# Attention scores and masks made two tiles at a time, two banks for the spread factor, and token stores issued by ScalarE

**Profiler page.** The page is one execution under the profiler, slowest core; times in us unless marked ns, Lnnn a source line. Parts: engine busy times, 40 slices in busy tenths (PEclk is TensorE's granted clock), DMA queues, the critical chain, the costliest instruction groups (busy, mean ns, idle before and its releaser), DMA issues. The chain is left out here.

```text
span 972.5 us, 14634 instructions
## 1 busy us (share of the span) xinstructions
PE 960.3 (99%) x5497; PEld 854.1 (88%) x5497; DVE 527.9 (54%) x1548; ACT 287.0 (30%) x682; POOL 53.9 (6%) x86
## 2 busy tenths in 40 slices
PE   9999999999999999999999899999999999999998
PEld 6778798999999999999898799899999999999997
DVE  5888788766679433536838828737214512222221
ACT  6888641111123222123224222212113311111111
POOL 0011000000000000103104004011000000000000
PEclk9999999999999999999999999999999999999999
DMA  9960032202306420431716704523235503311300
GB/s 258 286 175 12 2 109 82 82 1 82 125 32 184 165 98 1 147 98 49 238 44 197 231 1 123 174 62 117 79 124 162 145 18 98 98 49 49 98 33 33
DMA packets 83928, 101.16 MB, mean 104 GB/s; under 512 B 27761, under 2 KB 50769, under 8 KB 83858
## 3 DMA queue, kind: packets, MB, share of 16 engines
q1 hardware_dynamic: 80370, 90.46, 30.7%
q0 software_dynamic: 3200, 9.45, 3.3%
q10 hardware_dynamic: 288, 0.31, 0.1%
HBM read 67.17 MB, written 33.03 MB: 103 GB/s over the span
## 5 line engine op out<-in xcount | busy, mean ns | idle before, releaser
L807 DVE SCALAR_TENSOR_TENSOR hl<-pair_bank,hh 128x384 fp32r<-128x384 f32 x192 | 106.5, 555 | 368.4 <-ACT hh L570 367.8
L570 ACT ACTIVATE hh<-pair_bank 128x384 fp32r<-128x384 f32 x192 | 94.3, 491 | 586.6 <-PE pair_bank L1237 586.6
L1235 PE MATMUL pair_bank<-uh,w1h 128*128 128x384 f32 x768 | 260.8, 340 | 5.3 <-DVE ul L802 5.3
L1237 PE MATMUL pair_bank<-uh,w1l 128*128 128x384 f32 x768 | 259.3, 338 | 0.0
L1236 PE MATMUL pair_bank<-ul,w1h 128*128 128x384 f32 x768 | 258.3, 336 | 0.0
L1259 PE MATMUL bank<-w2h,hl 128*128 128x512 f32 x576 | 227.9, 396 | 0.0
L1258 PE MATMUL bank<-w2l,hh 128*128 128x512 f32 x576 | 227.5, 395 | 0.0
L1257 PE MATMUL bank<-w2h,hh 128*128 128x512 f32 x576 | 225.9, 392 | 1.2 <-DVE hl L807 0.9
L1235 PEld LDWEIGHTS pair_bank<-uh,w1h 128*128 128x128 f32 x768 | 144.6, 188 | 15.0 <-DVE ul L802 6.5
L1236 PEld LDWEIGHTS pair_bank<-ul,w1h 128*128 128x128 f32 x768 | 144.5, 188 | 7.2
L1237 PEld LDWEIGHTS pair_bank<-uh,w1l 128*128 128x128 f32 x768 | 144.3, 188 | 0.0
(11 more groups left out here) (112 smaller groups left out, 717.2 us busy)
## 6 DMA issues: line engine op xcount, KB each, us to landing
wraw<-w SPq DMA_DIRECT2D x64, 256.0 KB, 3.4
half<-res SPq DMA_DIRECT2D x36, 256.0 KB, 2.1
res<-half SPq DMA_DIRECT2D x12, 768.0 KB, 6.1
u_in<-un_t SPq DMA_DIRECT2D x48, 192.0 KB, 4.2
u_t<-acts SPq DMA_DIRECT2D x4, 1152.0 KB, 5.3
u_in<-u_t SPq DMA_DIRECT2D x6, 768.0 KB, 5.6
mixed<-res SPq DMA_DIRECT2D x18, 256.0 KB, 2.3
x<-mixed POOLq DMA_DIRECT2D x24, 192.0 KB, 5.3
```

Source lines behind the costliest of these rows:

```text
L570: nc.scalar.activation(hh[:, s % 2, :], hid_bank[s % 2][:, 0:GT], ACT.Relu).then_inc(s_hh, 1)
L807: nc.vector.scalar_tensor_tensor(hl[:, s % 2, :], hid_bank[s % 2][:, 0:GT], 0.0, hh[:, s % 2, :].bitcast(f32), ALU.max, ALU.subtract).then ...
L1235: mm(dst, w1h[:, f, c, :], uh[i][:, c, :], start=(c == 0), stop=False)
L1237: ins = mm(dst, w1l[:, f, c, :], uh[i][:, c, :], start=False, stop=(c == CT - 1))
```

**Starting point.**

| what | us |
|---|---|
| time, median of 3 | 974.46 |
| profiled execution: its time | 974.3 |
| its span | 972.5 |
| TensorE matmuls busy | 960.3 (99%) |
| VectorE busy | 527.9 (54%) |
| ScalarE busy | 287.0 (30%) |
| GpSimd busy | 53.9 (6%) |

**Computes.**

```python
# attention: heads 0-3 see the last 32 keys, heads 4-7 the keys of equal position modulo 32
scores = scale * np.matmul(q, k.transpose(0, 1, 3, 2))
mask_local = (rel >= 0) & (rel < 32)
mask_strided = (rel >= 0) & (pos[None, :] % 32 == pos[:, None] % 32)
attn = softmax(np.where(masks, scores, -1e9))
x = np.matmul(attn, v)                                  # then heads side by side: (4, 576, 512)

# first layer: a factor of rank 32 along the tokens
h = x.transpose(0, 2, 1) @ U @ V
u = x + h.transpose(0, 2, 1)
x = u + np.maximum(u @ w_ch1, 0.0) @ w_ch2

# second layer: Fourier mixing along tokens and channels, then a normalisation
u = x + np.real(np.fft.fft(np.fft.fft(x, axis=1), axis=2))
un = (u - mean(u)) / np.sqrt(var(u) + 1e-06)
out = u + np.maximum(un @ w_ch1, 0.0) @ w_ch2
```

**Modification.** In attention, the scores of tiles g and g+1 are made together when g is even, side by side in the two banks of pair_bank (the second tile 256 columns further on), and VectorE masks both in that step, after one wait for both. The additions of the spread factor, which stood one in a step, are made two at a time in the odd steps; for the first three batches the odd chunks of the spread go to the bank that only the warm-up matmuls used, so that TensorE waits for the addition before the last and not for the last. In the Fourier stage, the stores of normalised tokens move from SyncE's program to ScalarE's, each a step later than before (14 and 15 steps after the batch's start), and the number of blocks transposed in the first of the two steps is 3, 3, 5 and 4 for the four batches in place of 4.

```diff
--- before.py
+++ after.py
@@ -59,6 +59,7 @@
 TURNED_FIRST = (4, 8, 12, 16, 20, 28, 36, 48)
 TURNED = (6, 12, 18, 24, 30, 36, 42, 48)
 BEGIN = [PASS_STEPS + at for at in (18, 32, 46, 59)]
+TURN_FIRST = (3, 3, 5, 4)
 SIDE = 11
 
 
@@ -209,6 +210,10 @@
         bank = [pair_bank[:, i, :] for i in range(2)]
         bank += [ctx.enter_context(nc.psum_tensor(f"bank{i}", [P, 512], f32)) for i in range(2, 8)]
         g_bank, xt_bank, o_bank, h_bank, pt_bank = bank[3:]
+
+        def spread_bank(mb, i):
+            return bank[2] if mb < BATCH - 1 and i % 2 else h_bank
+
         hid_bank, out_bank, side_bank = (bank[0], bank[1]), (bank[2], bank[5], bank[7]), (bank[4], bank[3], bank[6])
 
         def sem(name):
@@ -358,12 +363,6 @@
                     sp.dma_start(dcs_raw[r0:r1].rearrange("p t c -> p (t c)"), dft_s[r0:r1]).then_inc(s_sraw, 16)
                 sp.dma_start(dcc_raw[:].rearrange("p t c -> p (t c)"), dft_c).then_inc(s_craw, 16)
 
-            def keep_un(b, i):
-
-                n = 2 * GROUPS * b + i
-                sp.wait_ge(s_tun, n + 1)
-                sp.dma_start(un_t[n], blocks[i]).then_inc(s_unst[i // 2], 16)
-
             def weights_step(s):
 
                 q, j = (s + FP) // PASS_STEPS, (s + FP) % PASS_STEPS
@@ -375,16 +374,6 @@
                 for i in pieces_at(j - 1) if j else ():
                     if i + RING < PP:
                         load_piece(PP * q + i + RING)
-
-            def dft_step(s):
-                for b in range(BATCH):
-                    o = s - BEGIN[b]
-                    if o == 13:
-                        for i in range(4):
-                            keep_un(b, i)
-                    if o == 14:
-                        keep_un(b, 4)
-                        keep_un(b, 5)
 
             load_first()
             load_v(0, 0)
@@ -413,7 +402,6 @@
                     keep_u1(group - 1)
                 if s == PASS_STEPS + 1:
                     load_tables()
-                dft_step(s)
                 if f == 2 and NG <= group + 1 < GROUPS_ALL:
                     load_u(group + 1)
                 if f == 3 and NG <= group + 1 < GROUPS_ALL:
@@ -618,6 +606,12 @@
 
                 act.wait_ge(s_var, b + 1)
                 nc.scalar.activation(lnw[:, 1, :], lnw[:, 0, :], ACT.Sqrt).then_inc(s_sd, 1)
+
+            def keep_un(b, i):
+
+                n = 2 * GROUPS * b + i
+                act.wait_ge(s_tun, n + 1)
+                nc.scalar.dma_start(un_t[n], blocks[i]).then_inc(s_unst[i // 2], 16)
 
             def normalise_second(b, t):
 
@@ -649,6 +643,12 @@
                         root(b)
                         for t in range(GROUPS):
                             normalise_second(b, t)
+                    if o == 14:
+                        for i in range(TURN_FIRST[b]):
+                            keep_un(b, i)
+                    if o == 15:
+                        for i in range(TURN_FIRST[b], 2 * GROUPS):
+                            keep_un(b, i)
 
             nc.scalar.dma_start(masks_sb[:], masks).then_inc(s_const, 16)
             nc.scalar.dma_start(consts[:], eye).then_inc(s_const, 16)
@@ -732,11 +732,11 @@
 
                 g, r, k = NQ * b + n, rows_of(n), keys_of(n)
                 kind = 2 if n >= NL else int(n > 0)
-                dve.wait_ge(s_scores, g + 1)
+                dve.wait_ge(s_scores, g + 2 - g % 2)
                 if g >= 4:
                     dve.wait_ge(s_pt, g - 3)
                 for i in range(HG):
-                    c = k * (i % 2)
+                    c = 2 * P * (g % 2) + k * (i % 2)
                     ins = nc.vector.tensor_tensor_reduce(
                         out=probs[0:r, g % 4, k * i:k * i + k], in0=pair_bank[0:r, i // 2, c:c + k],
                         in1=masks_sb[0:r, kind, 0:k], scale=-SCALE, scalar=3.0e38, op0=ALU.add, op1=ALU.min,
@@ -766,14 +766,14 @@
                 c = i // 2
                 dve.wait_ge(s_h, CH * mb + i + 1)
                 dve.wait_ge(s_xt_sb, NQ * mb + (NL if c < 2 else NQ))
-                x = xt[c // 2][:, c % 2, :]
+                x, h = xt[c // 2][:, c % 2, :], spread_bank(mb, i)
                 if i % 2 == 0:
-                    nc.vector.tensor_tensor(acts[:, c, mb, 0:HALF], h_bank[:, 0:HALF], x[:, 0:HALF],
+                    nc.vector.tensor_tensor(acts[:, c, mb, 0:HALF], h[:, 0:HALF], x[:, 0:HALF],
                                             ALU.add).then_inc(s_u, 1)
                 else:
-                    nc.vector.tensor_tensor(acts[:, c, mb, HALF:HALF + 1], h_bank[:, 0:1],
+                    nc.vector.tensor_tensor(acts[:, c, mb, HALF:HALF + 1], h[:, 0:1],
                                             x[:, HALF:HALF + 1], ALU.add)
-                    nc.vector.tensor_tensor(acts[:, c, mb, HALF + 1:SEQ], h_bank[:, 1:HALF],
+                    nc.vector.tensor_tensor(acts[:, c, mb, HALF + 1:SEQ], h[:, 1:HALF],
                                             x[:, SEQ - 1:HALF:-1], ALU.add).then_inc(s_u, 1)
 
             def dve_step(n, b, cur, prev):
@@ -787,12 +787,15 @@
                     take_parts(b - 1, n // 5)
                 if prev and n in (1, 6):
                     mix_split(b - 1, n // 6)
-                if cur:
+                g = NQ * b + n
+                if cur and g % 2 == 0:
                     mask_scores(n, b)
-                if prev and 1 <= n < 5:
-                    add_u(b - 1, n - 1)
-                if prev and 6 <= n < 10:
-                    add_u(b - 1, n - 2)
+                    mask_scores((g + 1) % NQ, (g + 1) // NQ)
+                for m in ((n - 1, n) if g % 2 else ()) if cur else (n,):
+                    if prev and 1 <= m < 5:
+                        add_u(b - 1, m - 1)
+                    if prev and 6 <= m < 10:
+                        add_u(b - 1, m - 2)
 
             def split_low(group, c):
 
@@ -1034,11 +1037,11 @@
                     if o == 12:
                         normalise(b)
                     if o == 13:
-                        for i in range(4):
+                        for i in range(TURN_FIRST[b]):
                             turn_normal(b, i)
                     if o == 14:
-                        turn_normal(b, 4)
-                        turn_normal(b, 5)
+                        for i in range(TURN_FIRST[b], 2 * GROUPS):
+                            turn_normal(b, i)
 
             for b in range(BATCH):
                 for n in range(NQ):
@@ -1094,8 +1097,8 @@
 
             def scores(n, b):
                 g, r, k, h = NQ * b + n, rows_of(n), keys_of(n), int(n >= NL)
-                dst = pair_bank
-                if g:
+                dst, half = pair_bank, 2 * P * (g % 2)
+                if g and g % 2 == 0:
                     pe.wait_ge(s_masked, g)
                 if g == 0:
                     pe.wait_ge(s_first, 32)
@@ -1105,7 +1108,7 @@
                 for slot in range(2):
                     for a in range(2):
                         rows = slice(DH * a, DH * a + DH)
-                        ins = mm(dst[0:r, a, k * slot:k * slot + k], q_sb[h][b % 2][rows, slot, q0:q0 + r],
+                        ins = mm(dst[0:r, a, half + k * slot:half + k * slot + k], q_sb[h][b % 2][rows, slot, q0:q0 + r],
                                  k_sb[h][b % 2][rows, slot, k0:k0 + k], start=True, stop=True)
                 ins.then_inc(s_scores, 1)
 
@@ -1171,10 +1174,12 @@
                     pe.wait_ge(s_mix, 2 * mb + c // 2 + 1)
                     if mb == 0 and i == 0:
                         pe.wait_ge(s_prep, 6)
-                if mb or i:
+                if mb == BATCH - 1:
                     pe.wait_ge(s_u, CH * mb + i)
+                elif CH * mb + i >= 2:
+                    pe.wait_ge(s_u, CH * mb + i - 1)
                 a = i % 2
-                mm(h_bank[:, 0:HALF], mix[:, P * (c % 2):P * (c % 2) + P],
+                mm(spread_bank(mb, i)[:, 0:HALF], mix[:, P * (c % 2):P * (c % 2) + P],
                    v3[:, HALF * a:HALF * a + HALF], start=True, stop=True).then_inc(s_h, 1)
 
             def pe_step(n, b, cur, prev):
@@ -1183,8 +1188,10 @@
                         return (n - lag, b) if cur else None
                     return (n - lag + NQ, b - 1) if prev else None
 
-                if cur:
+                g = NQ * b + n
+                if cur and g % 2 == 0:
                     scores(n, b)
+                    scores((g + 1) % NQ, (g + 1) // NQ)
                 if prev and 2 <= n < 5:
                     spread(b - 1, n - 1)
                 if prev and 7 <= n < 10:
```

**Forecast.** The prediction took the matrix engine, busy 99% of the span, as the bound. From 974.46 us it took 5.0 for the token stores and a net 1.2 in attention: 968.3 us, range 963.5 to 973.

**Outcome.** New time over old: 1.0028, so close to no change.

The changed kernel took 977.07 us (median of 12 runs, 976.16 to 980.34) against 974.57 us before (12 runs, 973.46 to 975.73): a ratio of 1.0028, interval 1.0019 to 1.0036. It is slower by 2.5 us, where a gain of 6.2 us was forecast.

The account below looks back on a forecast made before the run.

Parts of the forecast that it names:

- That matrix work bounds the kernel, so only idle stretches can be won: Whole kernel: the matrix engine is busy for 99% of the span, so only its idle or slow stretches can be won back.
- The charge for bunched vector work, 1.5 us: Attention: masks and additions coming in bunches delay the normalisation that the next weighted sum waits for; 1.5 us lost.
- The way to the other side: Attention: bunched vector work stalls the matrix engine 0.3 us in each of 44 steps (13 us), about 981 us; slower: 0.10.
- The gain from fewer blocks of scores, 2.0 us plus 0.7 of the waits for masks: Attention: pairing tiles halves the switches; a quarter of 7.9 us idle weight loads, 2 us, plus 0.7 us of mask wait.
- The gain from the token stores on ScalarE's queue, 5.0 us: Second batch's token stores: refill leaves about 3.2 us earlier; 4.3 + 1 us back, less about 0.3 for issues: 5.0 us.

**Why the prediction was wrong.**

**The main cause.** The forecast was 968.3 us, within 963.5 to 973, and the kernel took 977.07, against 974.57 before. The change made it slower because VectorE's second mask of each pair stands ahead of the normalisation that TensorE's next weighted sum waits for. All weighted sums share one PSUM bank, so each needs the tile before to be normalised. With the mask of the odd tile put back into its own step, and nothing else, the kernel took 971.20 us instead of 977.07, and TensorE's waits for normalised tiles fell from 9.9 to 3.6 us. With the masks left in pairs, but a second bank for the weighted sums of tiles 1, 3, 5 and 7 of the first batch, it took 973.07 us. So two ways of breaking the chain, one at the masks and one at the bank, gave back 5.9 and 4.0 us. (The lags below are those of VectorE's row sums in attention behind the same ones of the kernel before.)

**That matrix work bounds the kernel, so only idle stretches can be won: held, but read too narrowly.** TensorE was at 99% before, and the forecast looked for idle time to remove. In attention there was hardly any, so the pairing had little to win and all of its slack to lose: a step of the first batch took 1.94 us, and the loop of weighted sum, row sums, reciprocal, normalisation and next weighted sum 1.82 us, as seen with the scores in pairs and the masks single.

**The charge for bunched vector work, 1.5 us: the step that failed.** It named the right thing, that the normalisation comes later, and gave no row for its size. One could have been had from the trace of the kernel before: a tile's four masks start one every 0.21 us there, so eight in a row hold VectorE for some 1.7 us. In the kernel after, a weighted sum waited up to 1.0 us for the normalisation, and these waits came to 9.9 us. Attention lost 6.6 us net: some 4 to 4.6 in the first batch, where nothing else fills TensorE's odd steps, and some 0.7 in each later one. The way to the other side that the forecast gave, a stall of 0.3 us in each of 44 steps and 981 us in all, had this mechanism, at a chance of 0.10; it was too large because only every second step stalls, by about 1 us at the start of the first batch, and much less after it.

**The gain from fewer blocks of scores, 2.0 us plus 0.7 of the waits for masks: didn't come.** This is the second term that failed. The idle time of the weight loads ahead of the scores did fall, from 7.9 us in 20 places to 4.3 us in 12 in the kernel after (10 to 970 us):

```profile
PEld pair_bank L1111 <- issue: 4.3, 12, 0.4
```

But it only turned up elsewhere. With the scores paired and the masks single, attention still ended 0.57 us later than before: the odd step, relieved of its scores, ran into the 1.82 us loop and TensorE idled up to 0.48 us there. Cutting that loop in the first batch as well brought attention 0.39 us ahead of the kernel before, of which 0.30 us were there at the first tile. The kernel then took 969.69 us, not clear of the 970.47 us of the token stores alone. So no run shows a gain from pairing the scores, even with that help.

The Trainium skill (TensorEngine Tiling (Array Packing), Key Properties) says that changing the tiling mode drains TensorE. The trace fits that and doesn't prove it: the scores use 64 rows of the array where their neighbours use more, and the weight loads ahead of them stood idle for up to 0.4 us; no run here parts such a drain from the previous matmuls running out.

**The gain from the token stores on ScalarE's queue, 5.0 us: right in kind, 0.6 to 0.8 us too large, and that near partly by luck.** With the stores alone the kernel took 970.47 us against 974.92, 4.4 us less; in the trace of the full change it was 4.2 us. The refills did leave ahead of the stores, ScalarE's longest wait for a piece fell from 5.29 to 1.02 us, and the granted clock was 1.00, its upper level of 2.4 GHz, after TensorE's wait of 1.45 us, where it had averaged 0.66 after one of 4.31. But the forecast had the refill there before ScalarE asks, and only the first of two was: the second landed 5.3 us after its issue, 1.02 us late, and with the stores alone ScalarE waited 2.52 us for it. TensorE still waited 1.45 us (1.75 with the stores alone), and VectorE was busy for the whole 10 us around it, so the second batch gave 3.2 us and not 5. (The slot of the piece that ScalarE waited for before was freed at 533.45 us and not at 534.06, which is the next one's, so its refill left 3.8 us late and not 3.2; no term of the sum hangs on it.) Another 1.0 us, which the forecast had no term for, came from the third batch, where TensorE had idled 0.71 us near 624 us; without it the term would have been 1.8 us too large.

The Trainium skill (DMA: Bandwidth & Descriptors, Issuing engines are not separate DMA queues) says that transfers started by several engines end up on the same 16 DMA engines, and that issuing from more of them saves only the sequencers' time. What was saved here is larger than the issue time: six issues took 0.30 to 0.34 us each before, the run with the stores alone gained 4.4 us. SyncE's program had waited in order for four transposes with a ready refill behind them, and with the waits moved away the refill left as soon as its slot was free.

**The additions of the factor: no term in the sum, and rightly none by itself.** Alone they changed nothing (974.40 us against 974.92, ratio 0.9994, interval 0.9985 to 1.0004). But the pairs need them: with the pairs alone the kernel took 987.46 us, as the matmuls that spread the factor over the channels waited 5.3 us for additions behind the masks. The parts of this change don't add up one by one: the pairs cost 12.5 us alone and the additions nothing, and together they cost 6.6 us in attention.

**What stays open.** Whether the first mask of a pair could start before the second tile's scores are done wasn't tried: both tiles lie in the same two banks. The Trainium skill (PSUM — Partial Sum Buffer, PSUM bank collisions raise a hardware error) says that two engines must not access one bank in the same partitions at the same time; no run here shows it. The later batches' share of the loss, 2 to 3 us, was not taken apart further, and how the 4.4 us split between the new queue, the stores' later step and the new order of the transposes wasn't measured.

**What to carry to other kernels.**

When work is batched to save switches, look for the shortest loop that passes through a single buffer (here 1.82 us of a 1.94 us step) and ask what now stands in front of its links on each in-order engine; a gain of tenths of a microsecond on one engine is soon lost if the batch is longer than the loop's slack. Split the change by parts before judging it: here one part was worth 4.4 us, and another hid it. A queue that waits in program order for one producer holds back every ready transfer behind it (here a refill, by 3.8 us), so try transfers with different producers in different programs.

**What the runs showed of the hardware.**

One block of scores before, and two in a row in the kernel after:

```profile
17.47 0.71 PE L1108 MATMUL pair_bank<-k_str,q_str 64*126 64x126 f32 x8
```

```profile
18.39 1.15 PE L1111 MATMUL pair_bank<-k_str,q_str 64*126 64x126 f32 x16
```

Two blocks of scores in a row (16 recorded matmuls) took 1.15 us, and one block (8) 0.71 us, where the single blocks stood between other matmuls: 0.27 us less for a pair than twice one. The mean masks operation is recorded at 277 ns, but a row of them starts one every 0.21 us, as each overlaps the one before; the cost of a batch of eight is 1.7 us and not 2.2.
